# Moving the gate normalization's row sums and its last four rounds on VectorE to the end of a token pair

### What is the reference?

```python
logits = x @ w_gate                      # 2304 x 8
P = np.exp(logits - logits.max())
for _ in range(8):
    P /= P.sum(1, keepdims=True) + 1e-09     # row sum
    P /= P.sum(0, keepdims=True) + 1e-09     # column sum
    P *= N / E
for e in range(E):
    out += P[:, e:e + 1] * (np.maximum(x @ w1[e], 0.0) @ w2[e])
```

### What was edited?

The row sum after the exponential, which stood ahead of the add of pair 1's first product, now stands behind the last add (S3) of pair 0. The eight rounds stood at (pair, product) (1,4), (2,1), (2,4), (3,2), (4,0), (5,0), (6,0), (7,0); four stand now at (1,1), (1,4), (2,1), (2,4), and four behind the S3 add of pairs 3, 4, 5 and 6. The sum matmul of these four goes ahead of S1 (third product) of their pair. Two waits come to TensorE at the next pair's second and third product, since the inverses are put in the bank that the third will use.

```diff
-    GATES_AT, MAX_AT, SHARE_AT, EXP_AT = (0, 1), (0, 2), (0, 4), (1, 0)
-    ROUND_AT = [(1, 4), (2, 1), (2, 4), (3, 2), (4, 0), (5, 0), (6, 0), (7, 0)]
-    UNSCALED = ROUND_AT[-1][0]
+    GATES_AT, MAX_AT, SHARE_AT = (0, 1), (0, 2), (0, 4)
+    ROUND_AT = [(1, 1), (1, 4), (2, 1), (2, 4)]
+    END_ROUNDS = (3, 4, 5, 6)
+    SUMS_AT = ROUND_AT + [(p, S1) for p in END_ROUNDS]
+    UNSCALED = END_ROUNDS[-1] + 1
...
-                if (p, k) in ROUND_AT:
-                    pe.wait_ge(gate_vec, 5 + ROUND_AT.index((p, k)))
+                if (p, k) in SUMS_AT:
+                    pe.wait_ge(gate_vec, 5 + SUMS_AT.index((p, k)))
                     pe.matmul(to[:, 2 * P:2 * P + GATES], ones[:, :], gate_stat[:, 0:GATES], start=True, stop=True)
...
+                if first and p - 1 in END_ROUNDS and at == 1:
+                    pe.wait_ge(sums_read, END_ROUNDS.index(p - 1) + 1)
+                if first and (p == 1 or p - 1 in END_ROUNDS) and at == 2:
+                    pe.wait_ge(gate_vec, 5 if p == 1 else 6 + SUMS_AT.index((p - 1, S1)))
...
+            def round_at_end(p):
+
+                small = bank[bank_of(p, S3)]
+                if p == 0:
+                    dve.wait_ge(gate_act, 1)
+                    rows_then_columns(small)
+                if p in END_ROUNDS:
+                    inv = small[:, 2 * P + GATES:2 * P + 2 * GATES]
+                    dve.reciprocal(inv, bank[bank_of(p, S1)][:, 2 * P:2 * P + GATES]).then_inc(sums_read, 1)
+                    dve.wait_ge(sums_read, END_ROUNDS.index(p) + 1)
+                    scaled = scale_columns(inv)
+                    if p == END_ROUNDS[-1]:
                         scaled.then_inc(gate_vec, 1)
                         dve.wait_ge(gate_vec, 5 + SINKHORN_ROUNDS)
                     else:
...
                         add_product(e, p, at, k, parity, first)
+                        if first and k == S3:
+                            round_at_end(p)
```

More of the change, by code:

```diff
@@ L135, in attention_then_two_moes @@
     PHASE = 112
-    GATES_AT, MAX_AT, SHARE_AT, EXP_AT = (0, 1), (0, 2), (0, 4), (1, 0)
-    ROUND_AT = [(1, 4), (2, 1), (2, 4), (3, 2), (4, 0), (5, 0), (6, 0), (7, 0)]
-    assert all(k in FRESH for _, k in [GATES_AT, MAX_AT, SHARE_AT, EXP_AT] + ROUND_AT)
-    assert len(ROUND_AT) == SINKHORN_ROUNDS
-    UNSCALED = ROUND_AT[-1][0]
-    assert ROUND_AT[-1][1] == 0
+    GATES_AT, MAX_AT, SHARE_AT = (0, 1), (0, 2), (0, 4)
+    ROUND_AT = [(1, 1), (1, 4), (2, 1), (2, 4)]
+    END_ROUNDS = (3, 4, 5, 6)
+    SUMS_AT = ROUND_AT + [(p, S1) for p in END_ROUNDS]
+    assert all(k in FRESH for _, k in [GATES_AT, MAX_AT, SHARE_AT] + SUMS_AT)
+    assert len(SUMS_AT) == SINKHORN_ROUNDS
+    UNSCALED = END_ROUNDS[-1] + 1
     SCALED_IN = {(0, 7): (0, 4), (1, 0): (4, 7), (1, 1): (7, 10), (1, 2): (10, 12), (1, 3): (12, 14)}
@@ L337, in attention_then_two_moes @@
         t3_rest_ready = sem("t3_rest_ready")
+        sums_read = sem("sums_read")
         t_lo_ready = sem("t_lo_ready")
@@ L1550, in gate_step @@
                     dve.tensor_scalar(one_stat[:, 2:3], small[:, 2 * P:2 * P + 1], -1.0, None, ALU.mult).then_inc(gate_vec, 1)
-                if (p, k) == EXP_AT:
-                    dve.wait_ge(gate_act, 1)
-                    rows_then_columns(small)
                 if (p, k) in ROUND_AT:
@@ L1556, in gate_step, with scale_columns @@
                     link(dve.reciprocal(inv, small[:, 2 * P:2 * P + GATES]))
-                    scaled = dve.scalar_tensor_tensor(out=kept, in0=kept, scalar=float(N) / EXPERTS,
-                                                      in1=inv.unsqueeze(1).to_broadcast([P, TILES, GATES]), op0=ALU.mult, op1=ALU.mult)
-                    if (p, k) == ROUND_AT[-1]:
+                    link(scale_columns(inv))
+                    rows_then_columns(small)
+            def scale_columns(inv):
+                return dve.scalar_tensor_tensor(out=kept, in0=kept, scalar=float(N) / EXPERTS,
+                                                in1=inv.unsqueeze(1).to_broadcast([P, TILES, GATES]), op0=ALU.mult, op1=ALU.mult)
+            def round_at_end(p):
+                small = bank[bank_of(p, S3)]
+                if p == 0:
+                    dve.wait_ge(gate_act, 1)
+                    rows_then_columns(small)
+                if p in END_ROUNDS:
[4 more added lines that the diff above has]
+                    if p == END_ROUNDS[-1]:
                         scaled.then_inc(gate_vec, 1)
```

### Where does the old version spend its time?

One profiled execution on the slowest core, in us unless ns is written; L12 is line 12 of the kernel. 1 busy time (PEld: TensorE's weight loads), 2 busy tenths in 40 slices (PEclk: granted clock), 3 DMA queues, 4 the chain that ended last, 5 costly groups with the idle time before them and its releaser, 6 DMA issues.

```text
span 969.3 us, 25655 instructions
## 1 busy us (share of the span) xinstructions
PE 949.4 (98%) x9736; PEld 891.9 (92%) x9736; DVE 727.6 (75%) x2023; ACT 563.4 (58%) x1372; POOL 617.2 (64%) x570
## 2 busy tenths in 40 slices
PE   6999999899999999999999999999999999999998
PEld 5777755699999999999999999999999999999998
DVE  7777856488886787678767876787678767876775
ACT  5777624445577666556655665566556655665442
POOL 5545420245877497749774978497849784978453
PEclk9999999999999999999999999999999999999999
DMA  6788789502002200220022002200220022001111
GB/s 206 259 286 296 278 301 401 225 2 88 1 2 88 88 1 2 89 88 2 1 89 88 2 1 88 88 2 1 88 88 2 1 88 89 1 1 45 45 45 66
DMA packets 36969, 87.71 MB, mean 90 GB/s; under 512 B 3056, under 2 KB 3056, under 8 KB 36848
## 3 DMA queue, kind: packets, MB, share of 16 engines
q1 hardware_dynamic: 36848, 86.07, 24.6%
HBM read 81.35 MB, written 4.72 MB: 89 GB/s over the span
## 4 chain that ended last, share of the span: by engine, by line
PE 88%; ACT 4%; DVE 3%; issue 2%; POOL 2%; DMA 1%; POOLq 0%; ACTq 0%; DVEq 0%
PE bank L989 23%; PE bank L991 23%; PE bank L993 23%; PE bank L947 7%; PE bank L874 2%; PE bank L663 2%; ACT scores L1054 2%; PE bank L930 2%; PE bank L711 2%; DMA late_raw<-slot_w_in 1%; PE bank L652 1%; PE bank L696 1%; PE bank L721 1%; POOL t_split L582 1%; PE bank L737 1%
## 5 line engine op out<-in xcount | busy, mean ns | idle before, releaser
L577 POOL TENSOR_TENSOR s_split<-s_sum,s_split 128x512 fp32r<-128x512 f32 x288 | 367.4, 1295 | 185.8 <-ACT s_split L1142 183.0
L1596 DVE SCALAR_TENSOR_TENSOR acc<-bank,gate_now,acc 128x256 f32<-128x256 f32 x441 | 222.4, 514 | 143.2 <-PE bank L993 142.5
L1142 ACT ACTIVATE s_split<-s_sum 128x512 fp32r<-128x512 f32 x288 | 181.5, 632 | 250.3 <-DVE s_sum L1507 136.2
L989 PE MATMUL bank<-t_split,s_split 128*128 128x256 f32 x1008 | 281.1, 279 | 0.3 <-DVE acc L1590 0.2
L991 PE MATMUL bank<-t_split,s_split 128*128 128x256 f32 x1008 | 278.9, 277 | 0.0
L993 PE MATMUL bank<-t_split,s_split 128*128 128x256 f32 x1008 | 278.9, 277 | 0.0
L989 PEld LDWEIGHTS bank<-t_split,s_split 128*128 128x128 f32 x1008 | 189.2, 188 | 4.4 <-issue 2.7
L993 PEld LDWEIGHTS bank<-t_split,s_split 128*128 128x128 f32 x1008 | 189.7, 188 | 0.0
L991 PEld LDWEIGHTS bank<-t_split,s_split 128*128 128x128 f32 x1008 | 189.2, 188 | 0.0
L989 PE MATMUL bank<-t_split,a 128*128 128x256 f32 x576 | 161.0, 279 | 0.3 <-DVE acc L1590 0.3
L991 PE MATMUL bank<-t_split,a 128*128 128x256 f32 x576 | 159.6, 277 | 0.0
(11 more groups left out here) (226 smaller groups left out, 1990.7 us busy)
## 6 DMA issues: line engine op xcount, KB each, us to landing
raw<-big_w_in SPq DMA_DIRECT2D x14, 2048.0 KB, 8.3
mid_raw<-slot_w_in SPq DMA_DIRECT2D x8, 1024.0 KB, 7.5
early_raw<-slot_w_in SPq DMA_DIRECT2D x8, 1024.0 KB, 9.8
ring_raw<-slot_w_in SPq DMA_DIRECT2D x7, 1024.0 KB, 7.2
late_raw<-slot_w_in SPq DMA_DIRECT2D x6, 1024.0 KB, 7.9
q_ring<-q_tiles SPq DMA_DIRECT2D x18, 256.0 KB, 5.2
k_ring<-k_tiles SPq DMA_DIRECT2D x18, 256.0 KB, 5.6
out_rows<-acc SPq DMA_DIRECT2D x18, 256.0 KB, 2.0
```

Of the source, the lines that this page charges most:

```text
L577: pool.tensor_tensor(s_split[:, i, 1, :, :], s_sum[:, i, :, :], s_split[:, i, 0, :, :].bitcast(F32), ALU.subtract)\
L989: pe.matmul(to, left[:, 0, f, :], t_place(parity, k, 0)[:, f, :], start=(f == 0 and k in FRESH), stop=False, skip_group_check=k not in FRESH)
L1142: act.activation(s_split[:, i, 0, :, :], s_sum[:, i, :, :], ACT.Copy).then_inc(s_hi_ready, 1)
L1596: done = dve.scalar_tensor_tensor(out=to, in0=got, scalar=gate, in1=to, op0=ALU.mult, op1=ALU.add)
```

### What were the times without the change?

| what | value |
|---|---|
| median of 3 runs | 971.25 us (971.01 to 971.91) |
| profiled execution: time, span | 971.11 us, 969.3 us |
| PE / DVE / ACT / POOL busy | 98% / 75% / 58% / 64% of the span |
| granted TensorE clock | 0.998 |
| chain of waits | PE 88%, ACT 4%, DVE 3% |
| first L947 matmul of pairs 1 to 8 of expert 0 | 199.12, 209.84, 223.47, 234.90, 246.10, 257.31, 268.52, 279.60 us |
| the same of pair 0 of expert 1 | 290.11 us |
| an undisturbed pair later | 366.17 to 376.68 us |
| starts of the gates' sum matmul, L963 | 205.53, 212.75, 219.16, 227.18, 235.86, 247.07, 258.27, 269.49 us |
| first matmul of A11 in pair 2 | 211.28 us (its pair's L947 from 209.84 to 210.79 us) |
| block L930 (32 small matmuls, next expert) in pair 2 | 1.93 us from 215.78 us |

### What did the forecast say?

The prediction took TensorE to bound the stage: gains of 2.1 us in pairs 3 to 7 less 0.85 us lost in pairs 1 and 2, net some 1.2 us, giving 970.1 us, range 968.7 to 971.4.

### Faster or slower?

Run time stayed within half a per cent, down by 0.16%.

| | before | after |
|---|---|---|
| median, 12 runs each, side by side | 970.76 us (969.47 to 974.17) | 969.39 us (968.16 to 971.38) |
| ratio of the times, 95% interval | 1 | 0.9984 (0.9976 to 0.9992) |
| profiled execution: time, span | 971.11 us, 969.3 us | 969.13 us, 967.3 us |
| PE / DVE busy | 949.4 / 727.6 us | 946.3 / 728.4 us |

The kernel became 1.4 us faster by the medians (970.76 less 969.39), 0.16%, with an interval from 0.08% to 0.24%. VectorE does the same work as before; TensorE's busy time falls by 3.1 us, though it runs the same 9736 matmuls.

What follows compares the result with a forecast made beforehand.

Steps and rivals of the forecast that it cites:

- TensorE bounds the stage and its losses reach the end: Whole stage: TensorE works nearly without a gap, and what it loses here reaches the end unchanged.
- Each sum matmul costs about 0.23 us: All eight rounds: the sum matmul itself costs TensorE about 0.23 us and stays, eight times.
- The other 0.47 us of pairs 4 to 6: Pairs 4 to 6: some 0.47 us put down to VectorE, spending 1.95 us in the round while products wait.
- Pairs 4 to 6 would gain about 0.35 us each: Pairs 4 to 6: about 0.35 us gained each (1.05), first add delayed about 0.9 us instead of 1.95.
- All five terms: Gains in pairs 3 to 7: pair 3 about 0.6 us, pairs 4 to 6 about 0.35 each, pair 7 0.45.
- The wait ahead of the third product would be met barely: Late rounds: round ends near 272.2 us, third product starts at about 272.3, so the new waits are barely met.
- Pairs 1 and 2 would lose 0.85 us: Pairs 1 and 2: one more matmul (0.23 us), and the add pair 2's first product waits for about 0.6 later.
- The strongest way to a slower kernel: Pair 1's two VectorE rounds push into pair 2; pairs 4 to 7's third products wait 0.4 us and more; about 973.5 us.

### Why was the prediction right, and which of its sizes were off?

The main cause of the measured gain: the last four rounds of the normalization no longer stand ahead of a pair's first add, where VectorE held the products up, but behind its last add, where VectorE had been idle. Their sum matmuls moved with them, from the first product to the third. With three late rounds moved, the row sum and the first four rounds left in their old places and the eighth round left out, pairs 4 to 6 went from 11.2 us to 10.73 each and pair 7, then without a round, from 11.08 to 10.51, and the time to 0.9978 (0.9967 to 0.9988) of before. Packing a fourth round into pairs 1 and 2 to make room cost 1.09 us there and freed pair 3 of 0.92: that part alone gave 1.0000 (0.9988 to 1.0013).

**TensorE bounds the stage and its losses reach the end: right.** The pairs got 1.52 us shorter in sum, the time 1.4 us by the medians.

**Each sum matmul costs about 0.23 us: right.** An extra one added to four pairs of the changed kernel, waiting for nothing, made each 0.22 us longer, in two different places.

**The other 0.47 us of pairs 4 to 6 is VectorE's round ahead of the first add: right in size.** With the rounds kept in place and only their sum matmuls left out these pairs took 10.95 us, 0.44 more than an undisturbed 10.51; both together give 11.17, and 11.21 was measured. The complement is less clean. With the sum matmuls kept at the first product and the rounds cut to one reciprocal, two of the four pairs took 10.72, which is 10.51 and a sum matmul, but the other two 11.07 and 11.08, without any wait in the trace: TensorE stepped there at 0.1177 us a matmul instead of 0.1135. So the round alone is enough for its share of the loss, but taking it away does not always give it back. The kernel before had both, waits and long steps: 45, 47 and 68 of the steps of pairs 4, 5 and 6 were long, 0.116 to 0.119 us, which makes 0.2 to 0.3 of the 0.48 us of each. The long steps hardly added to the loss, they took the place of waits: with the late rounds in their old places and only the early ones packed, pairs with 78, 13 and 5 long steps took 11.24, 11.20 and 11.17 us. Cutting the rounds while their sum matmuls stayed gave pairs 4 to 6 only 0.75 us of the 1.42 that the change gave them. What remains argued is that the move of the sum matmuls was needed for the rest, as no run moved the rounds and left these behind.

**Pairs 4 to 6 would gain about 0.35 us each: too small.** The prediction counted 0.47 us as VectorE's doing and booked only 0.35; the one ground in its text is that the first add would still be delayed, by about 0.9 us. The add is delayed by 0.20 us (it starts 2.75 us behind the head of the pair, its first hidden matmul, where 2.55 is undisturbed), and it costs nothing: the pairs gained 0.46 to 0.48. Pair 3 gained 0.70 (said 0.6) and pair 7 gained 0.57 (said 0.45). All five terms come to 2.69 us, where 2.1 was said. Pair 7 held a piece that the prediction had no name for. Its VectorE work was 0.6 us and costs nothing, as the kernel with the rounds in place and without their sum matmuls shows (10.51 there); the 0.57 was 0.22 for the sum matmul and 0.35 from the longer step, 0.1177 us, which the prediction had put down to VectorE.

**The wait ahead of the third product would be met barely: right that it is met, wrong by how much.** The prediction placed VectorE's chain on the old timeline, with the last add 1.04 us behind the next pair's first hidden matmul. That lag was itself made by the round; with the round moved it is 0.20 us, and the chain ends 0.9 us ahead of the matmul that needs it. This is the feedback that the sum missed. The Trainium skill, in "TensorE: Matmul & The Clock Gate", section "Architectural detail: the array is 16× 32×32, not 1× 128×128", has VectorE's queue as strictly first in, first out; the traces agree, since the round delays the add behind it by its whole 1.95 us before the change, ready or not.

**Pairs 1 and 2 would lose 0.85 us: the right place and the right path, too small.** They lost 1.09. The prediction added one more sum matmul (0.23) and a later add: the row sum that leaves would save VectorE 1.4 us, the new round cost it 1.95, so the add for which pair 2's first product waits would come 0.6 us later. Counted from the head of pair 1, that add came 1.04 us later (12.72 after 11.68), and this is nearly the whole 1.09. The mis-sized term is what the row sum gives back. The first add did come 1.38 us sooner, but VectorE then waited 0.38 us for a copy by ScalarE, and its next operation came only 0.90 us sooner; from there it worked without a gap up to the add in question, so that 1.95 less 0.90 passed through. The extra sum matmul is no term beside it: TensorE waited for that add in any case. Along the way TensorE lost time in pair 1 that it would otherwise have waited at the head of pair 2: 0.22 us for the extra matmul, 0.23 for the first sum, which waits for the row sum that now runs behind pair 0, 0.18 ahead of the fifth product (0.43 us from the last matmul of the fourth to its first, after 0.25), and 0.15 by long steps. With the round at the second product of pair 1 left out of the changed kernel, pairs 1 and 2 together were 1.45 us shorter, 0.36 less than even before the change. So this one round is the whole loss, and the move of the row sum is a small gain that it covers.

**The sum:** 1.2 us was said, 1.4 measured by the medians, the gain under-sized by 0.6 and the loss by 0.3 (0.08 of that in pair 0, which is within the scatter). The two errors run against each other, and that the sum came out nearer than its parts is luck. The predicted 970.1 us also stood on 971.25 for the kernel before, which took 970.76 in the runs beside the changed one. The strongest way to a slower kernel, a backlog from pair 1 that runs on and a wait at every third product, did not happen: with the early rounds packed alone, pair 3 took 10.51 us, and the chain ends 0.9 us ahead of the third product.

What stays open is the longer step. It is the same stream of matmuls of 256 columns at a granted clock of 1.00, the 2.4 GHz level, with no wait in the trace, at 0.1177 or at 0.1135 us a matmul, for up to a whole pair. The traces narrow it down. The step changes only at a break (a wait, a sum matmul, the hidden products; the smallest was one step of 0.132 us) and then holds up to the next one. In the three kernels that have a sum matmul at the first product of pairs 4 to 7 (the kernel before, the one with the early rounds packed alone, the one with the late rounds cut), a pair behind one that ended with short steps took up the long step at its sum matmul, and a pair behind one that ended with long steps took up the short one, 12 of 12. An extra matmul of the same size in that place, without the sum's wait instruction and with another operand, did not do it (four pairs of four, each behind one that ended with short steps, at 0.1135), and in pairs 4 to 7 the long step was gone once the late rounds and their sum matmuls had moved. The Trainium skill, in the same page, section "Back-to-back issue gap", says that the spacing of such a stream is set by the weight loads and the matmuls together, and gives 262 cycles for an isolated matmul of 256 columns, by an estimate from that figure 0.109 us at 2.4 GHz. Both steps measured here are longer. Why a pair takes one or the other was not settled.

### What carries over to other kernels?

On an engine that serves a pipeline in order, put side work where that engine waits for the bottleneck anyway, not between a finished product and the read that frees its buffer: 1.95 us of it cost 0.44 us a pair in one place and nothing in the other. When placing it, count on the new timeline, since the lag that one sees in the old trace may be made by the very work that moves, and time saved ahead of an operation may be lost again on its other inputs (of 1.38 us saved here, 0.38 went to a wait for ScalarE). Before packing such work more densely to make room, price the packed stretch by itself: here that half paid 1.1 us to save 0.9.

### What did the runs show of the hardware that was not expected?

- At an unchanged granted clock of 1.00, TensorE ran the same 84 matmuls of 128x256 with a mean step of 0.1177 us in one pair and 0.1135 in the next (11.08 and 10.72 us a pair), and changed from one step to the other only at a break in the stream. A share of busy time of 100% shows nothing of it; only the distance between starts does.
- A matmul of 8 columns in plain f32, recorded as two, takes 0.22 us out of a stream of 256-column matmuls that step at 0.1135, twice what one of these costs. This held in both places tried.
